# A constant scan operand placed in PSUM, and expert ranks placed in the bank of the state products

## The chip, the cores and the metric

The kernel runs on one core of one Trainium2 chip. The metric is the device time of one execution, in microseconds (us). A core has five engines that run their own instruction queues and meet through semaphores: TensorE (PE; its weight loads are PEld), VectorE (DVE), ScalarE (ACT), GpSimd (POOL) and SyncE (SP). PE writes its products to PSUM, which has eight banks of 512 float32 per partition; POOL works on SBUF only in this kernel.

## The reference, cut to what matters

Three layers follow each other. The change lies in the first and in the routing of the second.

```python
# attention: a gated recurrence per batch (4), head (8); 768 steps, head_dim 48
for t in range(S):
    state = alpha[:, :, t, :, None] * state + einsum('bhd,bhe->bhde', k[:, :, t], v[:, :, t])
    y[:, :, t] = einsum('bhd,bhde->bhe', q[:, :, t], state)
# mixture: 3072 tokens of 384, 8 experts of width 1024, one expert for each token
e_idx = argmax(x @ w_gate)
out[mask] = gate_w * sigmoid(x @ w_output_gate)[e] * (relu(x[mask] @ w1[e]) @ w2[e])
# dense: h = (x @ w1) * (x @ w2) @ w3 ; result = h @ w_out
```

Inside a block of 128 steps the recurrence is written with products of alpha. `behind` is the running product of alpha from a step to the block's end, `before` the running product from the start divided by the whole. Then k is multiplied by `behind`, q by `before`, and the block becomes matrix products with a causal mask.

## The kernel before, in words

**Attention, one unit at a time.** A unit is one batch and one block of 128 steps, for all 8 heads; there are U = 24. For each unit `i`:
- DVE, `prepare(i)` (L849): the scan L857 makes `behind` (516 columns, four head pairs of 129), running from the last column to the first; L861 writes the reciprocals of its four first columns into `seed`; L865 multiplies k (`khat`); the scan L869 makes `before`; L874 multiplies q (`qhat`). A scan here computes `x = a * x + second` along the row. The second input is where a new head pair starts afresh: for L857 it is `fresh` (all 0, with 1 at every 129th column), for L869 it is `seed` (all 0, with the reciprocals at every 129th column). Both arrays are in SBUF, and so is `a`, the alpha of the unit.
- PE: `scores(i)` (L413, L418), then `attend(i-1)` (L430, L432), `gate(i-2)` (L441), `add_to_state(i)` (L449, into bank 5) and `turn_tokens(i-1)` (L458).
- ACT copies scores, state and tokens out of PSUM; POOL masks the scores (L350, two instructions a unit).
- DVE, `update(i)` (L882, two instructions), adds bank 5 to the carried state.

DVE's queue in iteration `i` is written out by hand: `prepare(i + 1)`, `update(i)`, and for some `i` routing work. PE's is `scores(i)` to `turn_tokens(i - 1)` as above. So `scores(i + 1)` needs `prepare(i + 1)`, and `update(i)` needs `add_to_state(i)`.

**Routing.** The 24 units form nine `GROUPS` of four or two units. For a group `(a, b)`, DVE runs `choose` (L904 to L910: the best expert of each token; the last, L910, is a chain of one short instruction for each unit) in iteration `b + 1`, and `assign` (L921 to L924: the slot of each token) in iteration `b + 2`. Between them PE runs `rank_group` (L467, L468) into `ps_rank`, which is bank 6. After the last group PE sums all experts' tokens into `ps_total` (L518, bank 5).

**Beside it.** POOL splits the first six weight pieces into high and low parts, a third of a piece in a unit (L312, 512 columns, both inputs in SBUF), and scatters finished tokens to DRAM (L341). Then comes a stretch that waits for the scattered tokens, then the experts' tiles and the dense layer, both nearly all PE (L496).

## Time and profile before

| what | us |
|---|---|
| median of three runs | 844.97 |
| the three runs | 840.92, 844.97, 845.34 |
| the profiled execution | 841.41 |
| its span on the core | 839.5 |

The rows of the trace count from the start of the span. Attention lasts from there to about 194 us, the wait for the scattered tokens to about 229 us, and all that follows is bound by PE. Engine rows give busy time; a row's bracket or last column says how long its engine had been idle before it and what ended that. PEclk is the granted clock of PE as a share of 2.4 GHz: 1.00 is 2.4 GHz, 0.50 is 1.2 GHz.

### The profile page before, as it was taken

The numbers are of one execution on the slowest core, as the hardware profiler recorded it, in microseconds if no ns is written. First come the engines' busy times: TensorE is split into PE (matmuls) and PEld (weight loads), VectorE is DVE, ScalarE is ACT, GpSimd is POOL, SyncE is SP. The second block draws the span as 40 slices with busy tenths as digits, with TensorE's granted clock in tenths as the row PEclk, the third lists the DMA queues.
The fourth block names the chain that finished last, engine by engine and source line by source line (L and its number), as shares of the span: only waits on it lengthen the run. The fifth ranks groups of instructions, "written<-read, shape, count | busy, mean of one in ns | idle before, by whom it ended". The sixth has DMA issues, their size and how long they took to land.

```text
span 839.5 us, 14186 instructions
## 1 busy us (share of the span) xinstructions
PE 808.4 (96%) x4705; PEld 721.5 (86%) x4706; DVE 351.3 (42%) x588; ACT 253.4 (30%) x534; POOL 264.7 (32%) x199
## 2 busy tenths in 40 slices
PE   5999889989799999999999999999999999999998
PEld 4989888888699999999999999888888888888886
DVE  6896987975532222222222222442333314233130
ACT  3544443543222222222322222322222212223130
POOL 3256647652251635652627520410100101000000
PEclk9988988999999999999999999999999999999999
DMA  5766757634974758884848811210110101000101
GB/s 180 242 193 225 223 195 235 210 114 145 320 250 127 243 151 286 276 251 171 263 152 269 262 38 54 76 39 25 33 32 25 37 37 37 25 12 0 38 0 38
DMA packets 43507, 116.04 MB, mean 138 GB/s; under 512 B 4816, under 2 KB 16848, under 8 KB 43472
## 3 DMA queue, kind: packets, MB, share of 16 engines
q1 hardware_dynamic: 19296, 56.39, 21.2%
q0 software_dynamic: 13664, 39.33, 14.1%
q10 hardware_dynamic: 10512, 19.86, 7.1%
q8 instruction: 21, 0.34, 0.2%
q14 instruction: 14, 0.11, 0.0%
HBM read 68.57 MB, written 17.10 MB: 102 GB/s over the span
## 4 chain that ended last, share of the span: by engine, by line
PE 92%; issue 2%; DMA 2%; SPq 1%; POOL 1%; DVE 1%; ACT 1%; ACTq 0%; POOLq 0%; DVEq 0%
PE bank L496 67%; PE bank L430 5%; PE bank L413 4%; PE bank L432 3%; PE bank L555 3%; PE bank L449 3%; PE bank L418 2%; PE bank L441 2%; PE bank L529 1%; PE bank L458 1%; PE bank L603 1%; DMA xn<-sorted_x 1%; DMA sorted_x<-x_all,slot 1%; DMA xd<-sorted_y,slot 0%; SPq L228 0%
## 5 line engine op out<-in xcount | busy, mean ns | idle before, releaser
L496 PE MATMUL bank<-xdt,wt 128*128 128x512 f32 x864 | 198.3, 390 | 0.0
L496 PEld LDWEIGHTS bank<-xdt,wt 128*128 128x128 f32 x864 | 161.8, 188 | 33.4
L496 PE MATMUL bank<-wt,xt_r 128*128 (+1 forms) x558 | 136.5, 398 | 0.8 <-DVE xt_r L1011 0.8
L496 PE MATMUL bank<-wt,ht_r 128*128 x744 | 137.2, 339 | 0.0
L325 POOL TENSOR_TENSOR wt<-stage,wt 128x1536 fp32r<-128x1536 f32 x32 | 112.0, 3500 | 53.5 <-DMA wt<-stage 53.2
L496 PEld LDWEIGHTS bank<-wt,ht_r 128*128 128x128 f32 x744 | 128.4, 188 | 0.1
L496 PEld LDWEIGHTS bank<-wt,xt_r 128*128 128x128 f32 x558 | 103.7, 190 | 21.5 <-issue 1.0
L496 PE MATMUL bank<-c_r,wp 128*128 128x512 f32 x432 | 98.9, 389 | 0.0
L496 PEld LDWEIGHTS bank<-c_r,wp 128*128 128x128 f32 x432 | 81.1, 188 | 16.8
L945 DVE TENSOR_TENSOR ht_r<-bank,ht_r 128x512 fp32r<-128x512 f32 x62 | 39.9, 686 | 127.7 <-ACT ht_r L712 127.7
L1086 DVE TENSOR_TENSOR c_sb<-bank,a_sb 128x512 f32<-128x512 f32 x48 | 33.2, 692 | 129.1 <-PE bank L496 125.0
L397 POOL DMA_INDIRECT xd<-sorted_y,slot x24 | 24.7, 1030 | 197.1 <-issue 97.1
L350 POOL TENSOR_SCALAR_AFFINE_SELECT att<-att 128x512 f32<-128x512 f32 x48 | 43.4, 926 | 78.7 <-ACT att L657 78.6
L823 ACT CAST c_r<-c_sb 128x512 fp32r<-128x512 f32 x48 | 29.8, 620 | 110.8 <-DVE c_sb L1086 110.8
L430 PE MATMUL bank<-v_nat,att 128*128 128x48 f32 x384 | 57.9, 276 | 0.0
L297 POOL DMA_DIRECT2D wt<-stage x36 | 24.4, 679 | 97.5 <-PE bank L496 68.8
L430 PEld LDWEIGHTS bank<-v_nat,att 128*128 128x128 f32 x384 | 55.1, 207 | 0.0
L1011 DVE TENSOR_TENSOR xt_r<-bank,xt_r 128x384 fp32r<-128x384 f32 x31 | 17.3, 558 | 87.2 <-ACT xt_r L753 87.2
L413 PE MATMUL bank<-qhat,khat 64*128 64x128 f32 x384 | 34.4, 329 | 19.9 <-issue 11.8
L413 PEld LDWEIGHTS bank<-qhat,khat 64*128 64x128 f32 x384 | 29.5, 228 | 24.2 <-issue 24.2
L1089 DVE TENSOR_TENSOR c_r<-c_sb,c_r 128x512 fp32r<-128x512 f32 x48 | 33.2, 692 | 33.3 <-ACT c_r L823 31.9
L753 ACT CAST xt_r<-bank 128x384 fp32r<-128x384 f32 x31 | 14.9, 480 | 100.8 <-PE bank L529 100.8
(115 smaller groups left out, 928.9 us busy)
## 6 DMA issues: line engine op xcount, KB each, us to landing
wt<-stage POOLq DMA_DIRECT2D x36, 768.0 KB, 6.0
stage<-in_stream SPq DMA_DIRECT2D x32, 768.0 KB, 5.1
qk_t<-in_qk SPq DMA_DIRECT2D x24, 512.0 KB, 5.0
al_t<-in_alpha SPq DMA_DIRECT2D x24, 258.5 KB
sorted_y<-yn ACTq DMA_DIRECT2D x31, 192.0 KB, 1.9
xn<-sorted_x ACTq DMA_DIRECT2D x30, 192.0 KB, 2.5
v_nat<-in_v SPq DMA_DIRECT2D x24, 192.0 KB, 2.4
stage<-in_stream ACTq DMA_DIRECT2D x6, 768.0 KB, 6.2
```

The source lines that it names most:

```text
L325: g.tensor_tensor(dst[LO], src, f32(dst[HI]), ALU.subtract).then_inc(weights, 1)
L350: g.affine_select(out=att[:, i % 2, r, :, :], in_=att[:, i % 2, r, :, :], compare_op=ALU.is_ge, fill=0.0, base=0, pattern=[[0, NP], [1, P] ...
L413: last = t.matmul(ps_s[r][:, p * P:(p + 1) * P], lhsT=khat[half, i % 2, p * P:(p + 1) * P], rhs=qhat[half, i % 3, p * P:(p + 1) * P], star ...
L430: t.matmul(ps_y[:, at_:at_ + D], lhsT=att[:, i % 2, r, p, :], rhs=v_nat[:, i % VD, 2 * p + r, :], start=r == 0, stop=r == 0, skip_group_ch ...
L432: last = t.matmul(ps_y[:, p * 2 * D:(p + 1) * 2 * D], lhsT=qhat[:, i % 3, p * P:(p + 1) * P], rhs=carried[:, i % 3, p, :], start=False, st ...
L449: last = t.matmul(ps_v[:, p * 2 * D:(p + 1) * 2 * D], lhsT=khn[:, p * P:(p + 1) * P], rhs=v_nat[:, i % VD, 2 * p:2 * p + 2, :].rearrange(" ...
L496: last = t.matmul(dst, lhsT=left(l, c), rhs=right(r, c), start=c == 0 and (l, r) == (HI, HI), stop=c == blocks - 1 and l == LO)
L555: last = t.transpose(ps_t[f // 4][:, f % 4 * P:(f % 4 + 1) * P], hn[:, f * P:(f + 1) * P], ident[:])
L823: s.copy(c_r[:, HI, f, :], c_sb[:, f % 2, :]).then_inc(c_high, 1)
L945: d.tensor_tensor(ht_r[:, n, LO, 4 * m:4 * m + 4, :].rearrange("p c t -> p (c t)"), banks[m][:, :], f32(ht_r[:, n, HI, 4 * m:4 * m + 4, :] ...
L1086: d.tensor_tensor(c_sb[:, f % 2, :], ps_ab[f % 2 * 2 + 1][:, :], a_sb[:, f % 2, :], ALU.mult).then_inc(c_made, 1)
L1089: d.tensor_tensor(c_r[:, LO, f, :], c_sb[:, f % 2, :], f32(c_r[:, HI, f, :]), ALU.subtract).then_inc(c_low, 1)
```

## The change

`fresh` and `seed` are gone. Banks 6 and 7 become one tensor, `last_two`, and its first 517 columns are `leads`, cleared once at the start. In each unit the DVE writes 1 into every 129th column of `leads`, scans L857 with it, writes the reciprocals over four of these ones, and scans L869 with it; the next unit writes the ones again. The memset comes with a semaphore of its own, `led`, since the scan behind it reads what it writes. `ps_rank` and `ps_total` move to free columns of bank 5, which holds the state products in its first 384 columns. So that PE does not write bank 5 while DVE reads it, PE now waits for `updated` (DVE has read the products) ahead of `rank_group`, and for `slots_made` (DVE has read the ranks) ahead of the `add_to_state` that comes after. The sum for `ps_total` is issued inside the last `rank_group`, and DVE's wait for ranks covers it. The arrays behind `fresh` and `seed` in SBUF move 4,224 bytes down.

```diff
--- before.py
+++ after.py
@@ -103,11 +103,11 @@
         wp = at("wp", [P, 2, FC, DM], F32R, wp_at)
 
 
-        (qk_t, al_t, behind, before, fresh, seed, khat, qhat, khn, att, state, carried, v_nat,
+        (qk_t, al_t, behind, before, khat, qhat, khn, att, state, carried, v_nat,
          x_t, later) = region(
             nc.sbuf_usable_end,
             ("qk_t", [P, QD, 2, NP, P], F32), ("al_t", [P, QD, RUN + 1], F32), ("behind", [P, 2, RUN], F32),
-            ("before", [P, RUN], F32), ("fresh", [P, RUN + 1], F32), ("seed", [P, RUN], F32),
+            ("before", [P, RUN], F32),
             ("khat", [P, 2, NP * P], F32), ("qhat", [P, 3, NP * P], F32), ("khn", [P, NP * P], F32),
             ("att", [P, 2, 2, NP, P], F32), ("state", [P, B, NP, 2 * D], F32), ("carried", [P, 3, NP, 2 * D], F32),
             ("v_nat", [P, VD, H, D], F32),
@@ -135,11 +135,15 @@
         c_r = nc.alloc_sbuf_tensor_at("c_r", [P, 2, FC, GN], F32R, offset=base[0] - 4 * 4 * WCOLS)
         assert 2 * FC * GN <= 4 * WCOLS
 
-        bank = [ctx.enter_context(nc.psum_tensor(f"bank{i}", [P, 512], F32)) for i in range(8)]
+        bank = [ctx.enter_context(nc.psum_tensor(f"bank{i}", [P, 512], F32)) for i in range(6)]
+        last_two = ctx.enter_context(nc.psum_tensor("last_two", [P, 1024], F32))
+        bank += [last_two[:, 0:512], last_two[:, 512:1024]]
+
+        leads = last_two[:, 0:RUN + 1]
 
         ps_s, ps_n, ps_y, ps_xt, ps_v = bank[0:2], bank[2], bank[3], bank[4], bank[5]
         ps_logit = [bank[4][:, DM + n * 2 * E:DM + (n + 1) * 2 * E] for n in range(LOGITS)]
-        ps_rank, ps_total = bank[6], bank[5][:, 0:E]
+        ps_rank, ps_total = bank[5][:, DM:DM + 4 * E], bank[5][:, DM + 4 * E:DM + 5 * E]
         ps_wp = [bank[7], bank[6]]
 
         ps_x, ps_h, ps_t, ps_o = bank[0], bank[1:3], bank[3:5], bank[5]
@@ -162,9 +166,9 @@
         held = sem("held")
         consts, consts0, pads, zeroed = sem("consts"), sem("consts0"), sem("pads"), sem("zeroed")
 
-        (behind_made, inverted, before_made, k_scaled, q_scaled, k_nat, k_nat_in, scored, att_in, masked,
+        (behind_made, led, inverted, before_made, k_scaled, q_scaled, k_nat, k_nat_in, scored, att_in, masked,
          kv_made, decayed, updated, y_made, x_kept, x_turned, x_t_in, logits_made, logits_in) = [sem(n) for n in (
-             "behind_made inverted before_made k_scaled q_scaled k_nat k_nat_in scored att_in masked "
+             "behind_made led inverted before_made k_scaled q_scaled k_nat k_nat_in scored att_in masked "
              "kv_made decayed updated y_made x_kept x_turned x_t_in logits_made logits_in").split()]
 
         route, exps, counted, ranked, slots_made, free_made, tables, routed, shift_made, zsel_made = [
@@ -465,8 +469,11 @@
                 wait(pe, slots_made, n)
                 dst = ps_rank[:, 0:(b - a) * E]
                 t.matmul(dst, lhsT=later[:], rhs=hot[:, a:b, :].rearrange("p u e -> p (u e)"), start=True, stop=False)
-                t.matmul(dst, lhsT=ones[:], rhs=upto[:, a:b, :].rearrange("p u e -> p (u e)"), start=False,
-                         stop=True).then_inc(ranked, 1)
+                last = t.matmul(dst, lhsT=ones[:], rhs=upto[:, a:b, :].rearrange("p u e -> p (u e)"), start=False,
+                                stop=True)
+                if b == U:
+                    last = t.matmul(ps_total, lhsT=ones[:], rhs=upto[:, U, :], start=True, stop=True)
+                last.then_inc(ranked, 1)
 
             pe.wait_ge(consts, 5)
             for i in range(U):
@@ -477,13 +484,17 @@
                     gate(i - 2)
                 for n, (a, b) in enumerate(GROUPS):
                     if i == b + 2:
+                        wait(pe, updated, 2 * i)
                         rank_group(n)
+                    if i == b + 3:
+                        pe.wait_ge(slots_made, n + 1)
                 add_to_state(i)
                 if i > 0:
                     turn_tokens(i - 1)
             attend(U - 1)
             gate(U - 2)
             turn_tokens(U - 1)
+            pe.wait_ge(updated, 2 * U)
             rank_group(len(GROUPS) - 2)
             gate(U - 1)
 
@@ -514,8 +525,6 @@
             pe.wait_ge(weights, WO)
             w3_part(0, front)
             rank_group(len(GROUPS) - 1)
-            pe.wait_ge(updated, 2 * U)
-            t.matmul(ps_total, lhsT=ones[:], rhs=upto[:, U, :], start=True, stop=True).then_inc(ranked, 1)
             w3_part(0, rear).then_inc(wp_made, 1)
             pe.wait_ge(slots_made, len(GROUPS))
             pe.wait_ge(free_made, 1)
@@ -838,10 +847,7 @@
         @block.vector
         def _(dve):
             d = nc.vector
-            d.memset(fresh[:, :], 0.0).then_inc(held, 1)
-            d.memset(seed[:, :], 0.0).then_inc(pads, 1)
-            dve.wait_ge(held, 1)
-            d.memset(fresh[:, 0:RUN + 1:SEG], 1.0).then_inc(pads, 1)
+            d.memset(leads, 0.0).then_inc(pads, 1)
 
             def segments(ap):
                 return ap.rearrange("p (n t) -> p n t", n=NP)
@@ -854,11 +860,13 @@
 
                 back = behind[:, i % 2, :]
                 wait(dve, decayed, i - 1)
-                d.tensor_tensor_scan(back[:, RUN - 1::-1], a[:, RUN:0:-1], fresh[:, RUN:0:-1], 1.0, ALU.mult,
+                wait(dve, before_made, i)
+                d.memset(leads[:, 0:RUN + 1:SEG], 1.0).then_inc(led, 1)
+                dve.wait_ge(led, i + 1)
+                d.tensor_tensor_scan(back[:, RUN - 1::-1], a[:, RUN:0:-1], leads[:, RUN:0:-1], 1.0, ALU.mult,
                                      ALU.add).then_inc(behind_made, 1)
                 dve.wait_ge(behind_made, i + 1)
-                wait(dve, before_made, i)
-                d.reciprocal(segments(seed[:, :])[:, :, 0:1], segments(back)[:, :, 0:1]).then_inc(inverted, 1)
+                d.reciprocal(segments(leads[:, 0:RUN])[:, :, 0:1], segments(back)[:, :, 0:1]).then_inc(inverted, 1)
                 dve.wait_ge(qk_in[i % QD], 16 * times(i, QD))
                 wait(dve, scored, i - 1)
                 wait(dve, k_nat, i - 1)
@@ -866,7 +874,7 @@
                                 ALU.mult).then_inc(k_scaled, 1)
                 dve.wait_ge(inverted, i + 1)
                 wait(dve, q_scaled, i)
-                d.tensor_tensor_scan(before[:, :], a[:, 0:RUN], seed[:, :], 0.0, ALU.mult, ALU.add).then_inc(
+                d.tensor_tensor_scan(before[:, :], a[:, 0:RUN], leads[:, 0:RUN], 0.0, ALU.mult, ALU.add).then_inc(
                     before_made, 1)
                 dve.wait_ge(before_made, i + 1)
                 wait(dve, scored, i - 2)
@@ -924,7 +932,7 @@
                 d.scalar_tensor_tensor(slot[:, a:b], ktop[:, a:b], float(REG), rank[:, a:b], ALU.mult, ALU.add).then_inc(
                     slots_made, 1)
 
-            dve.wait_ge(pads, 2)
+            dve.wait_ge(pads, 1)
             dve.wait_ge(zeroed, 4)
             dve.wait_ge(consts, 5)
             prepare(0)
@@ -965,7 +973,6 @@
             choose(len(GROUPS) - 1)
             assign(len(GROUPS) - 1)
 
-            dve.wait_ge(ranked, len(GROUPS) + 1)
             d.scalar_tensor_tensor(free_row[:], rev[:], float(REG), ps_total, ALU.mult, ALU.add).then_inc(route, 1)
             d.tensor_copy(total[:], ps_total).then_inc(route, 1)
             turns[0] += 2
```

On DVE this is one unit before. `behind`, `before`, `khat` and `qhat` are the four results of `prepare`.

```order
L857 SCALAR_TENSOR_TENSOR behind_66<-al_t_65,fresh_68 128x516 [waits inverted,decayed,k_scaled,alpha_in0]
L861 RECIPROCAL seed_69<-behind_66 128x4 [waits before_made,behind_made]
L865 TENSOR_TENSOR khat_70<-qk_t_64,behind_66 128x512 [waits k_nat,scored,qk_in0]
L869 SCALAR_TENSOR_TENSOR before_67<-al_t_65,seed_69 128x516 [waits q_scaled,inverted]
L874 TENSOR_TENSOR qhat_71<-qk_t_64,before_67 128x512 [waits y_made,scored,before_made]
```

And this is the same unit now.

```order
L864 MEMSET last_two 128x5 [waits decayed,inverted,before_made,k_scaled,alpha_in0]
L866 SCALAR_TENSOR_TENSOR behind_66<-al_t_65,last_two 128x516 [waits led]
L869 RECIPROCAL last_two<-behind_66 128x4 [waits behind_made]
L873 TENSOR_TENSOR khat_68<-qk_t_64,behind_66 128x512 [waits k_nat,scored,qk_in0]
L877 SCALAR_TENSOR_TENSOR before_67<-al_t_65,last_two 128x516 [waits q_scaled,inverted]
L882 TENSOR_TENSOR qhat_69<-qk_t_64,before_67 128x512 [waits y_made,scored,before_made]
```

One short instruction has come in ahead of the first scan; the rest keeps its order.

On PE, before, around the ranks of a group (`later` and `ones` are the triangle and the matrix of ones, `hot` and `upto` the chosen experts and their counts):

```order
L467 MATMUL bank6<-hot_85,later_78 128x16 [waits slots_made,counted]
L468 MATMUL bank6<-upto_87,ones_50 128x16
L449 MATMUL bank5<-v_nat_76,khn_72 128x96 [waits updated,v_in1,k_nat_in]
L449 MATMUL bank5<-v_nat_76,khn_72 128x96 x3
```

The same place now, and the state products of the unit behind it:

```order
L471 MATMUL bank5<-hot_83,later_76 128x16 [waits slots_made,counted,updated]
L472 MATMUL bank5<-upto_85,ones_50 128x16
L453 MATMUL bank5<-v_nat_74,khn_70 128x96 [waits updated,v_in1,k_nat_in]
L453 MATMUL bank5<-v_nat_74,khn_70 128x96 x3
...
L453 MATMUL bank5<-v_nat_74,khn_70 128x96 [waits v_in2,updated,k_nat_in,slots_made]
```

No product has moved; the wait for `updated` stands two products earlier, and the next unit's products have a wait for `slots_made` more. At the end, `ps_total` keeps its place behind the last ranks as well, but DVE is released behind it and not behind L468.

## Rows read from the trace of the kernel before

**Rows 1.** The page: busy us, share of the span, instructions of each engine

```profile
PE 808.4 (96%) x4705; PEld 721.5 (86%) x4706; DVE 351.3 (42%) x588; ACT 253.4 (30%) x534; POOL 264.7 (32%) x199
```

**Rows 2.** Busy time by stretch: us, engines, PEclk, DMA share, GB/s

```profile
20.00:48.00 28.00, 27.97 (x277) 26.61 (x278) 23.91 (x31) 15.37 (x39) 9.55 (x11) 1.00 0.74 240
...
56.00:69.00 13.00, 13.00 (x77) 12.24 (x74) 8.65 (x14) 3.65 (x9) 5.90 (x5) 0.51 0.53 164
...
84.00:118.00 34.00, 29.13 (x280) 27.58 (x279) 32.92 (x45) 15.96 (x42) 19.73 (x18) 1.00 0.73 234
...
149.00:183.00 34.00, 30.62 (x294) 29.14 (x295) 32.57 (x52) 16.45 (x44) 22.10 (x19) 0.99 0.43 144
...
229.00:839.00 610.00, 607.07 (x3070) 531.31 (x3069) 174.42 (x274) 154.14 (x285) 155.90 (x86) 1.00 0.35 113
```

**Rows 3.** DVE by line, 0 to 330 us: busy us, mean ns, idle before

```profile
L869 DVE TENSOR_TENSOR_SCAN before<-al_t,seed 128x516 f32<-128x516 f32 x24 | 39.3, 1638 | 0.0
L857 DVE TENSOR_TENSOR_SCAN behind<-al_t,fresh 128x516 f32<-128x516 f32 x24 | 33.0, 1374 | 2.6 <-POOL upto L275 2.0
L874 DVE TENSOR_TENSOR qhat<-qk_t,before 128x512 f32<-128x512 f32 x24 | 26.8, 1115 | 0.8
L865 DVE TENSOR_TENSOR khat<-qk_t,behind 128x512 f32<-128x512 f32 x24 | 20.4, 851 | 0.3 <-issue 0.3
L882 DVE TENSOR_TENSOR state<-bank,carried 64x192 f32<-64x192 f32 x48 | 17.0, 354 | 27.3 <-PE bank L449 26.3
...
L861 DVE RECIPROCAL seed<-behind 128x4 f32<-128x4 f32 x24 | 4.4, 182 | 0.8
```

**Rows 4.** One line each: duration ns min/median/max, first and last start

```profile
L857 DVE TENSOR_TENSOR_SCAN behind<-al_t,fresh x24: 1224/1233/3592, 4.0 to 176.4; 128x516 f32<-128x516 f32 x24
...
L869 DVE TENSOR_TENSOR_SCAN before<-al_t,seed x24: 1224/1654/3614, 6.0 to 180.7; 128x516 f32<-128x516 f32 x24
...
L945 DVE TENSOR_TENSOR ht_r<-bank,ht_r x62: 680/687/692, 227.3 to 514.5; 128x512 fp32r<-128x512 f32 x62
...
L953 DVE TENSOR_TENSOR ht_r<-w3n,ht_r x16: 679/684/3203, 192.4 to 527.4; 128x512 fp32r<-128x512 f32 x16
...
L844 DVE MEMSET fresh<- x1: 62/62/62, 2.0 to 2.0; 128x5 f32 x1
```

**Rows 5.** PE's waits, 0 to 190 us: total, times, longest

```profile
PE bank L413 <- issue: 11.8, 11, 1.7
```

**Rows 6.** Order of time, all engines, 84 to 107 us: start, us

```profile
83.95 2.27 DVE L857 TENSOR_TENSOR_SCAN behind<-al_t,fresh 128x516 f32<-128x516 f32 x1
...
105.59 3.61 DVE L869 TENSOR_TENSOR_SCAN before<-al_t,seed 128x516 f32<-128x516 f32 x1
105.64 1.25 POOL L350 TENSOR_SCALAR_AFFINE_SELECT att<-att 128x512 f32<-128x512 f32 x2
...
106.84 1.27 POOL L312 TENSOR_TENSOR wt<-stage,wt 128x512 fp32r<-128x512 f32 x1
```

**Rows 7.** Chain of waits: start, us, what; pauses ahead of `scores`

```profile
34.82 1.09 PE bank L413 x16
...
47.30 1.16 PE bank L413 x16
...
87.51 1.52 issue
...
116.78 1.67 issue
...
143.75 1.45 issue
...
181.09 1.69 issue
182.78 2.08 PE bank L413 x16
```

**Rows 8.** The same view, from 199 us: the sum for `ps_total`

```profile
199.66 0.37 PE L518 MATMUL bank<-upto,ones 128*128 128x8 f32 x2
```

## The prediction, written before the changed kernel had run

> **What bounds the kernel now.** I read the page first: PE is busy for 808.4 of 839.5 us and DVE for 42% [rows 1]. That share is an average over unlike stages, so I took busy time by stretch next. From 229 us to the end PE is busy for 607.07 of 610 us at the full clock [rows 2]; the change has nothing there, and whatever is won ahead of it moves this block forward as it is. The reader is to see three kinds of stretch in attention [rows 2]. From 20 to 48 us PE is full (27.97 of 28) at 2.4 GHz: PE sets the pace, and its `scores` start 12.48 us apart for two units, 6.24 us each [rows 7]. From 84 to 118 and from 149 to 183 us DVE is full (32.92 and 32.57 of 34) and PE is not (29.13, 30.62): DVE sets the pace. From 56 to 69 us PE is full again, but at a granted clock of 0.51, which is the 1.2 GHz level.
>
> Over the 17 units from `scores(6)` at 47.30 to `scores(23)` at 182.78 us [rows 7] PE's pace alone would take 17 x 6.24 = 106.1 us, or 109.4 with seven pairs of rank products (about 0.47 us each, an estimate from the 0.37 us of the pair for the total [rows 8]); it takes 135.5. The difference of 26 us is what a faster DVE could at most give. PE's waits say where it starts: `scores` stood for 11.8 us in 11 pauses, the longest 1.7 [rows 5]. The rest is about what the low clock takes: two stretches of 13 us, of which one stands in [rows 2], cost half of it each.
>
> **Why DVE is late.** A plain unit costs DVE two scans, a reciprocal, two products and two state updates. The scans take 1233 ns where they run undisturbed, but 1374 and 1638 in the mean; minimum, median and maximum are 1224/1233/3592 and 1224/1654/3614 [rows 3, 4]. Nothing in the scan's data changes from unit to unit, so the excess is a wait inside the instruction: 39.3 + 33.0 - 48 x 1.233 = **13.1 us**. One of 3.61 us shows its partner: it starts at 105.59, and from 105.64 POOL runs two masks and a third of a weight piece back to back until 108.11; 105.59 + 3.61 - 1.23 = 107.97 [rows 6]. So the scan stands until POOL has read. Which instructions suffer? Those with both inputs in SBUF. `L945`, of 512 columns with one input in PSUM, shows 680/687/692 ns in 62 instances from 227 us on, a stretch in which POOL is busy for 155.9 us [rows 2]; `L953`, the same size with both inputs in SBUF, reaches 3203 [rows 4].
>
> The Trainium skill has a rule for this (page "SBUF — State Buffer", section "Who interferes with whom"): the second SBUF input of a VectorE instruction comes through a read interface shared with GpSimd, and one with at most one SBUF input does not contend. The trace agrees, with the 692 against the 3203 ns.
>
> **The change part by part.**
> 1. *Both scans lose their second SBUF input.* The excess of 13.1 us goes, if a scan with one input in PSUM behaves as L945 does. No row shows such a scan. On its pace: L945 (PSUM and SBUF) has a median of 687 ns, L953 (both SBUF) 684 [rows 4], so I take 0 for the price of PSUM; the far end is a rival below. Not all of the 13.1 us lies on the path. I go by PE's pauses, since only there DVE was last, and take the scan's excess less the new memset, never more than the pause:
>  - `scores(11)`, pause 1.52 [rows 7], had a scan of 2.27 ahead [rows 6]: 1.04 - 0.13 = 0.9.
>  - The scan of 3.61 preceded one of the six small pauses. These share 11.8 - 1.52 - 2 x 1.67 - 1.45 - 1.69 = 3.8 us [rows 5, 7]; I give it 0.8, all of such a pause and some more of the same unit.
>  - `scores(23)`, pause 1.69 [rows 7], had the scan of 3.59 [rows 4]. POOL is still at its three instructions when the scan is over, and the product behind (`khat`, both inputs in SBUF) must wait for it, for about 1.0 of the 2.36: 2.36 - 1.0 - 0.13, about 1.3.
>  - Seven more units (`scores` 12, 13, 17, 18, 20, 21, 22) had the usual excess, 1654 - 1233 = 0.42 [rows 4]: 7 x (0.42 - 0.13) = 2.0.
>  - Two pauses of 1.67 [rows 7] come from the four-unit `choose`, with undisturbed scans: they get longer by the memset, -0.3.
>  Together 0.9 + 0.8 + 1.3 + 2.0 - 0.3 = **4.7 us**.
> 2. *The contention moves.* POOL, no longer stopped by scans, is done earlier, and `khat` and `qhat` keep both inputs in SBUF. They now take 851 and 1115 ns in the mean [rows 3], against 684 undisturbed [rows 4]: (0.17 + 0.43) x 24 = 14.4 us of excess. In the units with an excess of 0.42, `qhat` stands behind a third of a weight piece that had itself been held by the scan; this third now starts at about the scan's start and is nearly over when `qhat` comes. I take 0.2 us for seven units, **1.4**; the bounds are 0.4 for each (2.8) and, if the masks now meet `khat` instead, -0.29 for each (-2.0), which takes the usual gain back.
> 3. *The memset and its semaphore.* One more instruction in a unit, which the scan waits for. The 128x5 memset took 62 ns in SBUF [rows 4]; the reciprocal, of like size, 182 [rows 3]. I take 0.13, nearer the memset, and have counted it above. In the first unit it lies on the path as well: **+0.1**. From 0 to 0.2 a unit, the bounds are 1.3 us less and 1 more.
> 4. *Waits on PE.* `updated` ahead of `rank_group`: DVE runs `choose` behind that very update, and `counted`, which PE waited for already, comes later. `slots_made` ahead of `add_to_state`: what is queued behind it is `turn_tokens` and the next `scores`, and DVE's next update waits for it. But `assign` follows `update` on DVE within 0.74 + 0.6 us of the start of that unit's `scores`, and PE reaches the products four steps and nearly 5 us later. Cost 0, with 3 us of cover; if DVE stood there it would be 0.6 us for each of seven groups.
> 5. *The total in the last ranks.* `assign` of the last group is released behind the pair for the total, which ends at 200.03 us [rows 8], about 0.2 later than the ranks themselves; scatter, DMA and the stretch up to 229 us hang on it: **+0.2**. The clearing at the start (two long memsets become one) is hidden: DVE then waits 2.0 us for POOL [rows 3].
> 6. *The clock.* In the trace PE goes to 1.2 GHz behind the pauses of 1.67 (twice; one of them stands in the rows), 1.45 and 1.69 us, and not behind that of 1.52 or shorter ones [rows 2, 7]. The long falls stand behind `choose` pauses, which stay. Those of 1.45 and 1.69 shrink to about 1.0 and 0.4. The low clock makes `scores` 2.08 instead of 1.16 us [rows 7] and lasts for half a unit or more there, so each costs about 1.9 us; I count 2.5 of the 3.8 as won. A fall like the one from 56 to 69 us costs 13 x 0.5 = 6.5 [rows 2].
>
> **Sum** against the profiled execution's 841.41 us (span 839.5): -4.7 - 1.4 + 0.1 + 0.2 - 2.5 = -8.3, so 833.1. That execution was near the fastest of the runs shown (840.92, 844.97, 845.34); the median lies 3.6 above it. The new kernel will have such a spread, so I add half of this: **835.0**.
>
> **The rivals.**
> - *The scan itself slows down in PSUM.* It spends 1233 / 516 = 2.4 ns on a column, over twice what a product does (687 / 512 = 1.3 [rows 4]), so it steps differently, and one scan runs backwards across two banks. If a column took half as long again, 0.6 us a scan, each of 17 units would have 1.2 us more on DVE: +20 - 8 = 12 us, **853**. It decides from 8.3 / (12 x 2) = 0.35 us a scan on. For: no row shows a scan from PSUM. Against: products and updates (354 ns for 192 columns [rows 3]) don't mind. Chance 0.10.
> - *A fixed price for each instruction that touches PSUM.* L945 against L953 says at most some ns; if there were one of 0.065 us, three instructions in 12 units would give back 2.3 us, **837.5**. The Trainium skill states such a price (page "VectorE: DVE Perf Modes", section "The TRN2 errata — SBUF-src ops pay a fixed extra latency per instruction": 120 fixed cycles with a PSUM source against 58 at 0.96 GHz). Chance 0.10.
> - *The contention only moves.* `khat` and `qhat` take over what the scans lose (-2.0 in point 2 in place of +1.4), and the pauses, hardly shorter, keep their falls of the clock: -4.7 + 2.0 + 0.3 = -2.4, with half the spread **841**. For: POOL's work is the same. Against: the windows in which DVE needs both inputs shrink from 3.85 to 1.4 us a unit. Chance 0.20.
> - *One more fall of the clock.* Shorter pauses at other moments could hit one: 835 + 6.5 = **841.5**. Chance 0.10.
> - *The change doesn't do what it says*: scans still stand for POOL. Then only the memset is left, +0.13 x 12 + 0.3 = 1.9: **845** with half the spread. Chance 0.07.
> The forecast has the remaining 0.43.
>
> **How the numbers follow.** A measurement of this kernel can tell about 0.5% from no change, 4.2 us: faster is below 840.7. The forecast and the PSUM price are faster (0.53); of the two cases near 841 about a third is (0.10). That makes 0.63 faster; 0.25 the same (their rest and 0.05 of the unchanged case); 0.12 slower (the slow scan, and a little of the unchanged one with an extra fall). The forecast's own range goes from 829 (2.8 in point 2, both falls gone, no spread) to 840. For 8 in 10 I leave out the slow scan and some of each end: **828 to 846**.
>
> **What would show it.** Right: scans of 1.23 to 1.25 us at minimum, median and maximum; a memset of 0.06 to 0.2 us; `khat` and `qhat` no worse in the mean than 851 and 1115; PE's pauses ahead of `scores` at about 6 us; low clock still behind the first two `choose` of four units, but not around 145 and 183 us; the last scatter some 8 us earlier, and the block of 610 us unchanged. Wrong: a median scan above 1.3 us, products with a mean above 1.3 us, PE pauses ahead of L449, or a new stretch at 1.2 GHz.

## The result and the profile after

| what | before | changed |
|---|---|---|
| median of ten runs | 841.38 | 829.05 |
| lowest to highest | 840.3 to 848.83 | 821.78 to 836.91 |
| profiled execution, its span | 841.41, 839.5 | 827.33, 825.4 |

The ratio is 0.9819, with a 95% interval from 0.9777 to 0.986: the changed kernel is faster, and whether by more than 2% is open. A ratio leaves out the runs of a kernel that are more than 1.5% above its fastest, and for the changed kernel these are runs at a low clock of PE, so the medians are given beside the ratios that it matters for. The medians of all ten runs stand 12.3 us apart (0.985), the two profiled spans 14.1. The sum had forecast 8.3 us against the profiled execution.

The page of the changed kernel, its first part:

```profile
PE 802.1 (97%) x4705; PEld 716.3 (87%) x4706; DVE 332.9 (40%) x610; ACT 253.5 (31%) x534; POOL 250.1 (30%) x199
```

Its busy time by stretch (us, then PE, PEld, DVE, ACT and POOL, the granted clock, DMA share and GB/s), which answers to [rows 2]:

```profile
20.00:48.00 28.00, 28.00 (x279) 26.55 (x279) 22.00 (x39) 15.81 (x40) 8.62 (x10) 1.00 0.77 254
56.00:69.00 13.00, 13.00 (x70) 12.26 (x67) 7.90 (x14) 4.60 (x11) 5.25 (x6) 0.50 0.59 196
87.00:111.00 24.00, 23.65 (x235) 22.69 (x235) 21.37 (x41) 14.17 (x37) 15.73 (x17) 1.00 0.87 284
114.00:127.00 13.00, 12.44 (x67) 11.91 (x69) 7.59 (x16) 3.74 (x10) 5.53 (x6) 0.50 0.61 196
131.00:184.00 53.00, 52.58 (x506) 50.35 (x506) 40.98 (x99) 28.20 (x74) 30.10 (x32) 1.00 0.57 185
216.00:825.00 609.00, 605.86 (x3067) 530.21 (x3065) 174.37 (x275) 154.72 (x286) 156.17 (x86) 1.00 0.35 113
```

Where DVE had set the pace from 84 to 118 us, PE is now full (23.65 of 24 and 52.58 of 53 us), and DVE has room. The two stretches of about 13 us at 1.2 GHz are still there. The last block is as long as before (605.86 busy of 609 us).

DVE by line from 0 to 330 us (busy us, mean ns, idle before), for [rows 3], and three lines with minimum, median and maximum, for [rows 4]:

```profile
L866 DVE TENSOR_TENSOR_SCAN behind<-al_t,last_two 128x516 f32<-128x516 f32 x24 | 29.5, 1229 | 1.1 <-DVE last_two L864 0.3
L877 DVE TENSOR_TENSOR_SCAN before<-al_t,last_two 128x516 f32<-128x516 f32 x24 | 29.2, 1218 | 0.0
L882 DVE TENSOR_TENSOR qhat<-qk_t,before 128x512 f32<-128x512 f32 x24 | 21.2, 883 | 0.8
L873 DVE TENSOR_TENSOR khat<-qk_t,behind 128x512 f32<-128x512 f32 x24 | 20.4, 851 | 0.0
L890 DVE TENSOR_TENSOR state<-bank,carried 64x192 f32<-64x192 f32 x48 | 17.0, 355 | 31.1 <-PE bank L453 30.4
```

```profile
L866 DVE TENSOR_TENSOR_SCAN behind<-al_t,last_two x24: 1228/1228/1230, 4.2 to 168.0; 128x516 f32<-128x516 f32 x24
...
L877 DVE TENSOR_TENSOR_SCAN before<-al_t,last_two x24: 1214/1217/1222, 6.1 to 170.0; 128x516 f32<-128x516 f32 x24
...
L864 DVE MEMSET last_two<- x24: 62/62/62, 4.1 to 167.9; 128x5 f32 x24
```

Both scans run the same time in all 24 units, to within 8 ns. All of their 13.1 us of waits is gone (29.5 + 29.2 = 58.7 us for 48 scans). `qhat` fell from 1115 to 883 ns, `khat` stayed at 851. The memset takes 62 ns, and the scan starts 0.10 us after the memset's start.

PE's waits from 0 to 190 us, for [rows 5] (11.8 us in 11 pauses before), and the chain of waits for [rows 7], cut to the pauses ahead of `scores` and three late starts of it:

```profile
PE bank L417 <- issue: 4.4, 4, 1.8
```

```profile
53.12 1.81 issue
...
86.73 0.61 issue
...
112.75 1.81 issue
...
159.65 1.11 PE bank L417 x16
...
165.89 1.09 PE bank L417 x16
...
172.56 1.09 PE bank L417 x16
```

Two pauses are left behind a `choose` of four units, now 1.81 us where it was 1.67; a third has shrunk from 1.52 to 0.61. `scores` 21, 22 and 23 start 6.24 and 6.67 us apart: PE's own pace, without and with a pair of rank products. `scores(23)` starts at 172.56 and not at 182.78 us.

One place in order of time (start, us, engine) shows what is left between DVE and POOL, for [rows 6]:

```profile
96.05 1.29 POOL L354 TENSOR_SCALAR_AFFINE_SELECT att<-att 128x512 f32<-128x512 f32 x2 [0.93 <-ACT att L666]
...
96.18 1.22 DVE L877 TENSOR_TENSOR_SCAN before<-al_t,last_two 128x516 f32<-128x516 f32 x1
...
97.32 1.27 POOL L316 TENSOR_TENSOR wt<-stage,wt 128x512 fp32r<-128x512 f32 x1
97.43 1.70 DVE L882 TENSOR_TENSOR qhat<-qk_t,before 128x512 f32<-128x512 f32 x1
...
99.57 0.74 DVE L890 TENSOR_TENSOR state<-bank,carried 64x192 f32<-64x192 f32 x2 [0.44 <-PE bank L453]
```

The scan of `before` (L877) runs beside two masks of POOL without a wait. `qhat` (L882), both inputs in SBUF, stands for the third of a weight piece (L316): 1.70 us instead of 0.69. Nobody waits for it there, since DVE is then idle until PE's products for L890.

**Most of the spread of the runs goes with PE's clock.** Times follow the mean granted clock of a run, with a scatter of about 3 us. A line through the 43 timed runs of the kernel before that stood beside the kernels of the experiments (clock 0.962 to 0.992) gives 840.0 us at 0.98; one through 19 runs of the changed kernel (0.975 to 1.000) gives 831.1 us at 0.98. At one clock the kernels are thus about 9 us apart. The medians of the clock in these runs are 0.974 and 0.984, and that is the rest of the gain.

### The profile page after: what moved, and what is told of

It is laid out like the page before. It is cut to its first block, busy times and chain, and to the rows that moved or that the text cites. A ratio compares the mean times of both kernels' runs of the same rounds, so it can differ in the third digit from the quotient of the medians.

```text
span 825.4 us, 14201 instructions
## 1 busy us (share of the span) xinstructions
PE 802.1 (97%) x4705; PEld 716.3 (87%) x4706; DVE 332.9 (40%) x610; ACT 253.5 (31%) x534; POOL 250.1 (30%) x199
## 4 chain that ended last, share of the span: by engine, by line
PE 94%; DMA 2%; issue 1%; POOL 1%; DVE 1%; ACT 1%; POOLq 0%; DVEq 0%; SPq 0%; ACTq 0%
PE bank L507 57%; PE last_two L507 12%; PE bank L434 5%; PE bank L417 4%; PE bank L436 3%; PE bank L564 3%; PE bank L453 3%; PE bank L445 2%; PE bank L422 2%; PE bank L538 1%; PE bank L462 1%; PE bank L612 1%; DMA xn<-sorted_x 1%; DMA sorted_x<-x_all,slot 1%; DMA xd<-sorted_y,slot 0%
## 5 line engine op out<-in xcount | busy, mean ns | idle before, releaser
L507 PE MATMUL bank<-xdt,wt 128*128 128x512 f32 x648 | 151.4, 390 | 0.0
L507 PEld LDWEIGHTS bank<-xdt,wt 128*128 128x128 f32 x648 | 121.3, 188 | 25.0
L507 PE MATMUL bank<-c_r,wp 128*128 128x512 f32 x288 | 66.3, 389 | 0.0
L507 PEld LDWEIGHTS bank<-c_r,wp 128*128 128x128 f32 x288 | 54.1, 188 | 11.2
L354 POOL TENSOR_SCALAR_AFFINE_SELECT att<-att 128x512 f32<-128x512 f32 x48 | 33.3, 717 | 82.4 <-ACT att L666 82.4
L507 PE MATMUL last_two<-xdt,wt 128*128 128x512 f32 x216 | 52.9, 389 | 0.0
L1093 DVE TENSOR_TENSOR c_sb<-bank,a_sb 128x512 f32<-128x512 f32 x24 | 16.6, 692 | 81.3 <-PE bank L507 77.3
L507 PEld LDWEIGHTS last_two<-xdt,wt 128*128 128x128 f32 x216 | 40.5, 188 | 8.4
```

The source lines that it names most:

```text
L354: g.affine_select(out=att[:, i % 2, r, :, :], in_=att[:, i % 2, r, :, :], compare_op=ALU.is_ge, fill=0.0, base=0, pattern=[[0, NP], [1, P] ...
L507: last = t.matmul(dst, lhsT=left(l, c), rhs=right(r, c), start=c == 0 and (l, r) == (HI, HI), stop=c == blocks - 1 and l == LO)
```

## The experiments

**One scan at a time.** e1 takes only the second input of `behind` from PSUM, e2 only that of `before`.

```diff
 # e1                                            # `seed` is back in SBUF, no memset in a unit
-d.reciprocal(segments(leads[:, 0:RUN])[:, :, 0:1], ...)
+d.reciprocal(segments(seed[:, :])[:, :, 0:1], ...)
-d.tensor_tensor_scan(before[:, :], a[:, 0:RUN], leads[:, 0:RUN], 0.0, ALU.mult, ALU.add)
+d.tensor_tensor_scan(before[:, :], a[:, 0:RUN], seed[:, :], 0.0, ALU.mult, ALU.add)
 # e2                                            # `fresh` is back in SBUF, no memset in a unit
-d.tensor_tensor_scan(back[:, RUN - 1::-1], a[:, RUN:0:-1], leads[:, RUN:0:-1], 1.0, ALU.mult, ALU.add)
+d.tensor_tensor_scan(back[:, RUN - 1::-1], a[:, RUN:0:-1], fresh[:, RUN:0:-1], 1.0, ALU.mult, ALU.add)
```

Expected of e1: 

> The changed kernel, but only the scan of `behind` takes its second input from PSUM (written once, no memset in a unit); `seed` is back in SBUF. Theory (the scans waited for POOL at the second SBUF input): `behind` runs 1228 ns at minimum, median and maximum as in the changed kernel, while `before` keeps waits: median 1650, mean above 1500 ns. The excess of `behind` was 33.0 - 24 x 1.233 = 3.4 us, of `before` 9.7, so most of the gain is missing: 835 to 840 us. Rival (the gain comes from the moved addresses in SBUF or from the ranks' bank): both scans free of waits, or the whole gain with either form: 825 to 830 us.

Expected of e2: 

> The changed kernel, but only the scan of `before` takes its second input from PSUM; `fresh` is back in SBUF and there is no memset in a unit. Theory: `before` 1217 ns at minimum, median and maximum; `behind` keeps its rare long waits (maximum above 2 us, median 1233). 9.7 of the 13.1 us of excess are gone, so most of the gain stands: 828 to 834 us. Rival (addresses or bank): the same time as with only `behind` in PSUM.

The scans in e1 and then in e2 (busy us, mean ns, idle before):

```profile
L878 DVE TENSOR_TENSOR_SCAN before<-al_t,seed 128x516 f32<-128x516 f32 x24 | 45.2, 1882 | 0.0
L867 DVE TENSOR_TENSOR_SCAN behind<-al_t,last_two 128x516 f32<-128x516 f32 x24 | 29.5, 1229 | 3.3 <-POOL upto L279 1.9 <-issue 0.4
```

```profile
L867 DVE TENSOR_TENSOR_SCAN behind<-al_t,fresh 128x516 f32<-128x516 f32 x24 | 33.2, 1384 | 3.3 <-POOL upto L279 1.9 <-issue 0.4
L878 DVE TENSOR_TENSOR_SCAN before<-al_t,last_two 128x516 f32<-128x516 f32 x24 | 29.4, 1225 | 0.5
```

Each scan is free of waits exactly where its second input is in PSUM (1229 and 1225 ns) and keeps them where it is in SBUF (1882 and 1384 ns). That settles what the operand does to a scan. The times: e2 832.2 us, ratio 0.9855 (0.9805 to 0.9904), as expected. e1 826.36 us, ratio 0.9808 (0.9739 to 0.9878), 9 us less than expected and inside the range of the rival, by which the gain comes from something else than the scans. Its four runs had clocks of 0.991 to 0.995, above most others, and PE still paused 13 times for 9.4 us. So I ran e1 again with more runs, beside the changed kernel.

Expected of the changed kernel again: 

> The changed kernel once more, to stand on one chip beside the next. Theory (two levers: DVE's waits, and how long PE then stays at 1.2 GHz): 829 us in the median, from 822 at a mean clock of 0.99 to 833 at 0.975; at the clock at which the kernel before takes 834 to 836 us (0.98 to 0.99) it takes 12 us less, so the clock is not the whole of the gain.

Expected of e1 again: 

> The kernel of e1 again, with more runs, since its time missed what was expected by 10 us at four runs and a clock of 0.991 to 0.995. If that was luck with the clock: some runs at 0.97 to 0.98, a median of 830 to 836 us, above the changed kernel beside it. If the form itself has fewer falls of the clock: all runs above 0.985 and a median of 824 to 828 us, with the scan of `before` still at a mean above 1.8 us.

The changed kernel gave 820.76 us, ratio 0.9669 (0.9614 to 0.9724), and 0.973 by the medians. The seven runs reach from 813.42 at a clock of 1.0 to 836.24 at 0.98. In the profiled one, that of 836.24, both scans are as free of waits (1228 and 1217 ns), but `scores(11)` waits for 1.81 us and not for 0.61, and PE is at 1.2 GHz three times between 40 and 180 us, for about 14, 9 and 3 us. e1 gave 827.99 us, ratio 0.9824 (0.9773 to 0.9874), with clocks from 0.980 to 0.997. So the form of e1 does gain some 15 us and mostly keeps a high clock, though its `before` scan waits as long as ever. Most of this gain is the clock: a line through its ten runs gives 837.7 us at 0.98 and 828.4 at 0.99, where the lines above give 840.0 and 834.9 for the kernel before and 831.1 and 822.9 for the changed one. At one clock e1 thus gains 2 to 7 us, the whole change 9 to 12. In its profile the pause of 1.66 us ahead of `scores(7)` is followed by a unit of 7.7 us, in that of the changed kernel a pause of 1.81 by one of 11. Why the clock falls less in e1 stays open.

**All but PSUM** (e3): `leads` is an array in SBUF; the memset in each unit, the shared bank and the waits of PE stay.

```diff
-        leads = last_two[:, 0:RUN + 1]
+        # leads: an SBUF tensor [P, RUN + 1] behind `before`
```

> All of the change except the memory: `leads` is one array in SBUF, the ones are written again in each unit, ranks share bank 5 with the state products and PE has the new waits. Theory: no gain at all, scans with the excess of before (means near 1.37 and 1.64 us), and the memset on top, 0.1 us in some 12 units: 841 to 844 us where the kernel before has 841. Rival (the gain comes from the order, the shared bank or one array instead of two): 825 to 832 us, scans shorter than before.

```profile
L876 DVE TENSOR_TENSOR_SCAN before<-al_t,leads 128x516 f32<-128x516 f32 x24 | 41.6, 1733 | 0.0
L865 DVE TENSOR_TENSOR_SCAN behind<-al_t,leads 128x516 f32<-128x516 f32 x24 | 32.3, 1346 | 1.1 <-DVE leads L863 0.3
```

The scans (busy us, mean ns) wait as before, and the time is 844.48 us, ratio 1.0022 (0.9982 to 1.0062). The order, the one array, the bank of the ranks and addresses moved by half as much bring nothing together; what is left is the memory of the operand. (The full move of the addresses, 4,224 bytes, was not run by itself.) PE's new waits do not show: it never stands ahead of the state products (L453) in the changed kernel from the second unit on.

**Whom the scans waited for** (e4 on the kernel before, e5 on the changed one): POOL's subtraction for the low parts of six weight pieces is left out.

```diff
-                ins = g.tensor_tensor(low, whole, high, ALU.subtract)
+                ins = g.memset(f32(low), 0.0)
```

Expected of e4: 

> The kernel before, with the low parts of the first six weight pieces left out: POOL's 18 subtractions of 512 columns (two SBUF reads each) become memsets of the same columns, which only write. Theory: the scans lose the waits that these caused but not those for the masks. Of the excess of 13.1 us in the scans at least half goes (maximum below 2.3 us), `qhat` falls from a mean of 1115 ns towards 750, and the time falls by 8 to 14 us, to 827 to 833. Rival (POOL's reads are not what the scans wait for): means of 1374 and 1638 ns stay, and the time within 2 us of 841.

Expected of e5: 

> The changed kernel with the same part left out as in e4 (POOL's 18 subtractions are memsets that only write). Theory (two causes: DVE's waits for POOL's reads, and the low clock behind PE's pauses): with no subtraction left, scans, `qhat` and the short chain of `choose` are all near their undisturbed times, PE pauses stay below 0.8 us, PE never goes to 1.2 GHz between 40 and 180 us, and the time is that of e4 (813.4) or up to 2 us less: 811 to 815 us. Rival (the change gains something that has nothing to do with POOL): it keeps most of its own gain of 12 to 15 us on top of e4, 800 to 805 us.

DVE in e4 and then in e5 (busy us, mean ns), and between them the pauses ahead of `scores` in the chain of e4:

```profile
L869 DVE TENSOR_TENSOR_SCAN before<-al_t,seed 128x516 f32<-128x516 f32 x24 | 36.6, 1524 | 0.0
L857 DVE TENSOR_TENSOR_SCAN behind<-al_t,fresh 128x516 f32<-128x516 f32 x24 | 31.0, 1292 | 2.6 <-POOL upto L275 2.0
...
L874 DVE TENSOR_TENSOR qhat<-qk_t,before 128x512 f32<-128x512 f32 x24 | 17.3, 723 | 0.8
...
L910 DVE TENSOR_TENSOR upto<-upto,hot 128x8 f32<-128x8 f32 x24 | 6.6, 274 | 0.8
```

```profile
54.05 0.64 issue
...
80.11 0.64 issue
...
106.16 0.64 issue
```

```profile
L873 DVE TENSOR_TENSOR khat<-qk_t,behind 128x512 f32<-128x512 f32 x24 | 20.5, 855 | 0.1
...
L882 DVE TENSOR_TENSOR qhat<-qk_t,before 128x512 f32<-128x512 f32 x24 | 16.6, 692 | 0.8
L918 DVE TENSOR_TENSOR upto<-upto,hot 128x8 f32<-128x8 f32 x24 | 6.6, 275 | 0.8
```

e4 takes 813.45 us, ratio 0.9658 (0.9599 to 0.9716), more of a gain than expected; e5 takes 815.96 us (0.9701; 0.9652 to 0.9751). The first point: the two are the same. Without POOL's 18 subtractions the change is worth nothing, so all that it gains has to do with them. These runs do not part their reads from their time: a memset of a third takes POOL 519 ns, where the subtractions took 1638 and 1715 in the mean. The second missed: the scans of e4 lost 2.7 + 2.0 = 4.7 us of their 13.1, not half. The other 8.4 us of waits stay, with the masks as the POOL work that is left, and they cost nothing that the times show. What fell with the subtractions is `qhat` (1115 to 723 ns), the short chain of `choose` (360 to 274). PE's pauses are 0.64 us at most, and it has no stretch at 1.2 GHz between 20 and 180 us, in e4 as in e5.

**Pauses behind `choose`** (e6 on the changed kernel, e7 on the one before):

```diff
-    GROUPS = [(0, 4), (4, 8), (8, 12), (12, 14), (14, 16), (16, 18), (18, 20), (20, 22), (22, 24)]
+    GROUPS = [(a, a + 2) for a in range(0, 24, 2)]
```

Expected of e6: 

> The changed kernel with twelve groups of two units in place of three of four and six of two. `choose` then costs DVE 1.5 us every other unit, not 2.7 to 3.8 us in three of them. Theory (what is left over of the loss are the three pauses of 0.6 to 1.8 us behind a `choose` of four units, and two falls of the clock behind them, 5.6 us each): no pause above 1 us, at most one short stretch at 1.2 GHz after 40 us, three more pairs of rank products at 0.45 us: 811 to 819 us. Rival (the falls come at their moments whatever the pause): stretches of 12 us at 1.2 GHz stay, 827 to 832 us.

Expected of e7: 

> The kernel before with the same groups of two units. Theory: the long pauses behind `choose` shrink here too, but the scans' waits for POOL (13 us) stay, so PE still pauses 10 times or more in sum near 8 us: 826 to 836 us, at least 8 us above the changed kernel with pairs. Rival (groups of two are worth the same as the change and do the same thing): within 3 us of the changed kernel with pairs.

e6, one stretch (us, PE, PEld, DVE, ACT, POOL, clock) and three lines of DVE:

```profile
20.00:184.00 164.00, 160.76 (x1515) 153.45 (x1514) 134.92 (x319) 86.45 (x225) 85.79 (x92) 1.00 0.68 226
```

```profile
L873 DVE TENSOR_TENSOR khat<-qk_t,behind 128x512 f32<-128x512 f32 x24 | 24.5, 1020 | 0.0
...
L882 DVE TENSOR_TENSOR qhat<-qk_t,before 128x512 f32<-128x512 f32 x24 | 16.6, 692 | 0.8
...
L918 DVE TENSOR_TENSOR upto<-upto,hot 128x8 f32<-128x8 f32 x24 | 4.0, 166 | 0.8
```

e6 takes 817.8 us, ratio 0.9727 (0.9681 to 0.9772), inside what was expected; e7 takes 837.07 us, 0.992 (0.9882 to 0.9959), 1 us above what was expected. Shorter `choose` groups alone give 0.8%. With the scans free of POOL, PE is busy for 160.76 of 164 us at the full clock. No pause is longer than 0.62 us. POOL now meets `khat` (1020 ns) and no longer `qhat` or the chain. e7 kept 12 pauses of 11.4 us in sum, and five falls to 1.2 GHz, two of them for some 14 us.

**The moment of POOL's reads** (e8 on the changed kernel, e9 with groups of two as well): the third of a weight piece ahead of the unit's two masks.

```diff
             def step(i):
+                for n in range(FIRST):
+                    if 0 <= i - third_step[n] < 3:
+                        third_of_piece(n, i - third_step[n])
                 if i < U:
...
-                for n in range(FIRST):
-                    if 0 <= i - third_step[n] < 3:
-                        third_of_piece(n, i - third_step[n])
```

Expected of e8: 

> The changed kernel with POOL's third of a weight piece ahead of the two masks of a unit and not behind them. The same instructions, at another moment of DVE's unit. Theory (what counts is which DVE instruction with two SBUF inputs a POOL read meets): it no longer meets the chain of short instructions in `choose`, whose four-unit form falls from 2.7 to about 1.5 us, or meets `qhat` of the unit before; the pauses of 1.8 us fall below 1 us: 815 to 825 us. Rival (moment makes no difference, or the masks come late and hold up `attend`): 828 us or more.

Expected of e9: 

> The changed kernel with groups of two units and with POOL's third of a piece ahead of the masks. In e6 three pauses of 0.6 us at most are left, in sum 1.7 us, so there is little more to win: 812 to 819 us if the third meets nothing that matters, and above 820 us if, as in e8 at its one pause of 2.6 us, it makes the masks or `khat` late.

e8 takes 824.34 us, ratio 0.9811 (0.9748 to 0.9873): no clear difference from the changed kernel. e9 takes 834.49 us, 0.9866 (0.9788 to 0.9945), worse than e6 by 17. In order of time, e8 and then e9:

```profile
120.66 2.46 DVE L873 TENSOR_TENSOR khat<-qk_t,behind 128x512 f32<-128x512 f32 x1
...
121.28 1.28 POOL L316 TENSOR_TENSOR wt<-stage,wt 128x512 fp32r<-128x512 f32 x1
...
125.09 1.23 PE L417 MATMUL bank<-qhat,khat 64*128 64x128 f32 x8 [2.61 <-issue]
```

```profile
128.17 0.70 DVE L913 TENSOR_TENSOR key<-logit,top 128x16 f32<-128x16 f32 x1
...
129.32 0.62 DVE L916 TENSOR_TENSOR hot<-rev,ktop 128x16 f32<-128x16 f32 x1
...
129.97 1.79 DVE L918 TENSOR_TENSOR upto<-upto,hot 128x8 f32<-128x8 f32 x2
...
130.47 1.27 POOL L316 TENSOR_TENSOR wt<-stage,wt 128x512 fp32r<-128x512 f32 x1
...
135.97 1.37 PE L417 MATMUL bank<-qhat,khat 64*128 64x128 f32 x10 [1.82 <-issue]
```

In e8 `khat` starts at 120.66, meets a third of POOL from 121.28 to 122.56 us, and takes 2.46 us; PE stands for 2.61 us, and its clock falls for about 3. In e9 the short instructions of `choose` take 0.70, 0.62 and 1.79 us for two, and PE stands for 1.82. The moment of POOL's third decides which instruction waits, in e9 with 17 us; the moment that I picked was no better in e8 and a worse one in e9. Behind two pauses of 1.80 us in e8, ahead of the `scores` at 80.51 and 107.71, PE stayed at the full clock; behind the one of 1.82 in e9 it had a mean of 0.57 from 136 to 140 us. In e9 the clock also fell between 57 and 58 us, where PE had been busy for 12.8 of the 13 us before: there was no pause ahead of that fall.

**The memset off the path** (e10, with groups of two): the ones are written behind the scan of `before` (and once at the start, which the cut leaves out).

```diff
-                d.memset(leads[:, 0:RUN + 1:SEG], 1.0).then_inc(led, 1)
-                dve.wait_ge(led, i + 1)
+                wait(dve, led, i + 1)
...
                 dve.wait_ge(before_made, i + 1)
+                d.memset(leads[:, 0:RUN + 1:SEG], 1.0).then_inc(led, 1)
```

> The changed kernel with groups of two units, and with the ones for the next unit written behind the scan of `before`, where the next scan does not wait for them. In the changed kernel the scan starts 0.10 us behind the memset. If that is the memset's price on the path, the pauses of e6 (1.7 us in sum) shrink by at most 0.3 us and the time is that of e6 within its spread, 814 to 819 us. If the semaphore between two neighbouring instructions cost more than its gap shows, 810 to 813 us.

815.2 us, ratio 0.9703 (0.9639 to 0.9766): that of e6 within the spread, and so is its best run (812.98 and 814.42). PE's pauses fell from 1.7 to 0.8 us in sum, more than the 0.3 expected, but the times do not show it. e6 and e10 are the fastest complete kernels here, each below the 829.05 us of the changed one.

## Why the prediction missed, point by point

The direction was right and the measured median lies in the range, but the gain of 8.3 us in the sum was 14.1 between the profiled spans. Two terms were mis-sized. The accounting below is of one execution of each kernel; another profiled execution of the changed one took 9 us more.

- *What bounds it*: right. DVE set the pace in most units, and with the scans free PE does. The block of 610 us did not change.
- *Point 1, the scans*: the mechanism is shown (e1, e2, e3), with waits falling from 13.1 to 0 us. That PSUM costs a scan nothing: right, 1228 and 1217 ns against 1233 and 1224.
- *Point 2, the contention moves*: **mis-sized**. It was +1.4 us, with a lower end at -2.0. `khat` and `qhat` together lost 5.6 us of waits and, on balance, gained none. In the seven units for which I took 0.2 us, `qhat` had a mean of 1.75 us and now has 0.89. Unit 12, before and now, shows how (start, us):

```profile
93.03 2.18 POOL L312 TENSOR_TENSOR wt<-stage,wt 128x512 fp32r<-128x512 f32 x1
...
94.17 1.58 DVE L874 TENSOR_TENSOR qhat<-qk_t,before 128x512 f32<-128x512 f32 x1
```

```profile
90.40 1.78 POOL L316 TENSOR_TENSOR wt<-stage,wt 128x512 fp32r<-128x512 f32 x1
...
92.22 0.69 DVE L882 TENSOR_TENSOR qhat<-qk_t,before 128x512 f32<-128x512 f32 x1
```

The third of a weight piece, 1.27 us long where nothing holds it, had itself been held by the scan and then met `qhat`. Now it runs beside the scan, which does not wait for it, and is over before `qhat` starts. By the starts of `scores`, the four units up to `scores(14)` became 0.9, 0.6, 0.8 and 0.9 us shorter and the six up to `scores(23)` 1.5, 1.2, 0.4, 0.9, 0.6 and 1.8; the seven others of the 17 together 0.2 longer. That makes 9.4, and 8.2 without the 1.2 of the unit that had been at 1.2 GHz. Points 1 and 2 had 6.1. In most of those units PE's pause closed altogether, so DVE got more time back than the path could use.
- *Point 3, the memset*: 0.14 to 0.15 us for 0.13 (the first `scores` at 8.21 for 8.06 us, the pauses behind `choose` 1.81 for 1.67). Right.
- *Points 4 and 5*: no pause for `updated` or `slots_made`; the last `assign` starts behind the sum's products, at 186.82 us, some 0.2 late. Right.
- *Point 6, the clock*: **mis-sized**, 2.5 us, where 1.2 + 2.9 = 4.1 were measured. I had counted two short falls, at 145 and 183 us; both went: 1.2 us for the first, in the sum above. A third, that I had left out, slowed PE around the last ranks, from 196 us; now PE is at the full clock there. From the start of `scores(23)` to the first scatter that waits for the last `assign` it took 18.5 us before (201.29 - 182.78) and 15.6 now (188.19 - 172.56), of which I had about 1.3. Over many runs, the change of the clock's median from 0.974 to 0.984 is worth 5 to 8 us by the two lines. That the long falls behind the four-unit `choose` stay in this profile was right. But such a pause does not always bring one: e1 and e8 have pauses of 1.67 and 1.80 us without. And by the granted clock the changed profile has two falls where the kernel before shows none: from 198 to 202 us, and from 14.6 to 18, where the products before were as slow all the same (`scores(1)` took 2.01 us).
- *What no point had*: `scores(6)` stands 0.9 us earlier (46.38 for 47.30), 0.8 of it won in the first two units: there the eight state products took 1.13 us for 2.01 and `scores(1)` 1.60 for 2.01, PE's faster pace for a moment. Nothing in the change aims at this, so I call it luck. With the 9.4 and the 2.9 above this makes 13.2 of the 14.1; the last 0.9 fell between the scatter and the end. Against the sum: 8.2 for 6.1, 4.1 for 2.5, and 1.8 that no point had; the costs of 0.3 are inside the measured figures.
- *The base*: I took a median 3.6 us above the profiled execution; ten runs put it at 841.38, on the profiled one. So 835.0 stood for a gain of 6.4 us over the median before, where 12.3 were measured. On the changed kernel the half that I added was right: its median lies 1.7 us above its profiled execution, for 1.8.

Of the rivals, the slow scan, the fixed price of PSUM, the unchanged waits and the contention that only moves are all refuted by the scans' and products' rows. The one more fall of the clock came, at 198 us, but three others went. On the price of PSUM the Trainium skill (page "VectorE: DVE Perf Modes", section "The TRN2 errata — SBUF-src ops pay a fixed extra latency per instruction") has the higher fixed cost with a PSUM source. The trace differs: a scan with one input in PSUM took 1217 to 1229 ns, with both in SBUF 1224 to 1233 where nothing disturbed it. The measurement decides. Of the rule on the shared read interface (page "SBUF — State Buffer", section "Who interferes with whom") e1, e2 and e3 show both sides: 1229 or 1225 ns with one SBUF input, 1346 to 1882 with two.

## What to carry to other kernels

An instruction of DVE with two inputs in SBUF has a neighbour: look at minimum, median and maximum of one line, and if they differ at equal shape, look for POOL's reads at that moment; one operand in PSUM ends it, if a bank can be freed. Ask of a wait inside an instruction who pays for it: nearly two thirds of the scans' excess stayed in e4 (8.4 of 13.1 us), and e4 is as fast as e5, whose scans do not wait. Where PE's pace and DVE's lie close, the pause that is left can decide, for PE's clock may fall behind it, and a work item of uneven size (`choose` for four units) is then the next thing to cut up.

## What the runs showed of the hardware

- One binary, the changed kernel, took from 813.42 us at a mean granted clock of 1.0 to 836.24 at 0.98, and its median was 829.05 in one set of runs and 820.76 in another. A comparison of kernels that let PE pause needs the clocks beside the times.
- A hundredth of the mean clock goes with about 5 us in the kernel before and about 8 in the changed one, by the two lines above. It may be that the first waits for DVE anyway and hides part of the slow stretch; that is not shown.
- Pauses of PE up to 0.85 us, in e4, e5, e6 and e10, were not followed by 1.2 GHz between 20 and 180 us; one of 0.60 in e1, at 153 us, was, for about 3 us. Behind pauses of 1.5 to 2.6 us it lasted 9 to 14 us, or 3 to 4, or did not come, in one kernel at different places, and in e9 it came once without a pause: such a pause is a risk and not a price, and what else brings the fall is open.
- DVE reads a bank pair of PSUM in one scan of 516 columns, forwards (1217 ns) and backwards (1228 ns), at the speed of SBUF (1224 and 1233), and clears 517 columns across the pair in 489 ns, as it clears as many in SBUF.
